# The opening of a chunked recurrence fused with two MLPs: order of the first chunk's work, and of the first loads

## The diff under test

In the first chunk, VectorE masks the scores before it takes the own sums, and makes the value pieces in the order 3, 0, 1, 2. TensorE waits for them two at a time, in all chunks, where it waited for all eight. The state update's matmuls become a function of their own: after the first up-projection for chunk 0, where they also wait for the copy of x, and at the same place as before for the others. The copy of x of chunk 0 waits for the update no longer. Of the matmuls without a use, 3 go ahead of the scores and 3 behind them. The loads of the second chunk's values and of the third chunk's r, k, w stand behind 3 and 4 weight slots, where they stood behind 6 and 9.

```diff
@@ -98,6 +98,11 @@
 def out_rows(j, hh):
 
     return HEADS[hh if j < 2 else 1 - hh]
+
+
+def value_order(c):
+
+    return (KC, 0, 1, 2) if c == 0 else range(NJ)
 
 
 def restarts(c):
@@ -421,12 +426,12 @@
                         load_slot(0)
                         load_slot(1)
                         sp.dma_start(rkw[1][:, :], rkw_in[1]).then_inc(rkw_loaded[1], 16)
-                        for n in range(2, FS):
+                        load_slot(2)
+                        sp.dma_start(vv[1][:, :], v_in[1]).then_inc(v_loaded[1], 16)
+                        load_slot(3)
+                        load_rkw(2)
+                        for n in range(4, FS):
                             load_slot(n)
-                            if n == 5:
-                                sp.dma_start(vv[1][:, :], v_in[1]).then_inc(v_loaded[1], 16)
-                            if n == 8:
-                                load_rkw(2)
                     else:
                         for n in range(FS):
                             load_slot(n)
@@ -558,7 +563,8 @@
                             wait(act, h_done, t.step(0) - FS)
                             wait(act, x_moved, moves(t.first))
                         wait(act, y_done, c + 1)
-                        wait(act, u_done, kept(c + 1))
+                        if c > 0:
+                            wait(act, u_done, kept(c + 1))
                         groups = KC if c == 0 else NJ
                         y = y_bank[:, 0:groups * C].rearrange("p (j c) -> p j c", j=groups)
                         if t.raw:
@@ -703,7 +709,7 @@
                         wait(dve, a_masked, (c + 1) * 2)
                         wait(dve, own_done, c + 1)
                         wait(dve, y_done, c)
-                        for j in range(NJ):
+                        for j in value_order(c):
                             for hh in range(2):
                                 cols = slice(j * C, (j + 1) * C)
                                 h = hh * NJ + j
@@ -813,8 +819,8 @@
                         nc.vector.memset(one_half[:, :], 0.5).then_inc(biases, 1)
                         suffixes(0)
                         queries(0)
+                        scores(0)
                         own_sums(0)
-                        scores(0)
                         add_own(0)
                         suffixes(1)
                         next_state(0)
@@ -894,7 +900,8 @@
                         b = c % 2
                         if c > 0:
                             wait_result(pe, c - 1)
-                        wait(pe, a_ready, (c + 1) * H)
+                        if c > 0:
+                            wait(pe, a_ready, (c + 1) * H)
                         wait_v(pe, c)
                         if not restarts(c):
                             wait(pe, state_ready, kept(c))
@@ -905,7 +912,10 @@
                                                      start=j % 2 == 0, stop=False, skip_group_check=True)
                         if c == 0:
                             wait(pe, v_first_loaded, 16)
-                        for j in range(KC if c == 0 else NJ):
+                        for n, j in enumerate(value_order(c)):
+                            wait(pe, a_ready, c * H + 2 * (n + 1))
+                            if c == 0 and j == KC:
+                                continue
                             cols = slice(j * C, (j + 1) * C)
                             for hh in range(2):
                                 rows = out_rows(j, hh)
@@ -918,16 +928,20 @@
                                                         a_sb[:, hh, cols], start=c > 0 and restarts(c) and j % 2 == 0, stop=True,
                                                         skip_group_check=True)
                         last.then_inc(y_done, 1)
-                        if keeps(c):
-                            wait(pe, k_nat_ready, kept(c) + 1)
-                            for j in range(NJ):
-                                to = slice(j * HP, (j + 1) * HP)
-                                for hh, rows in enumerate(HEADS):
-                                    h = slice((2 * j + hh) * HP, (2 * j + hh + 1) * HP)
-                                    last = nc.tensor.matmul(u_bank[rows, to], k_nat[:, h],
-                                                            vv[b][:, h], start=j == 0, stop=True,
-                                                            skip_group_check=True)
-                            last.then_inc(u_done, 1)
+
+                    def update(c):
+
+                        if c == 0:
+                            wait(pe, x_raw_done, 1)
+                        wait(pe, k_nat_ready, kept(c) + 1)
+                        for j in range(NJ):
+                            to = slice(j * HP, (j + 1) * HP)
+                            for hh, rows in enumerate(HEADS):
+                                h = slice((2 * j + hh) * HP, (2 * j + hh + 1) * HP)
+                                last = nc.tensor.matmul(u_bank[rows, to], k_nat[:, h],
+                                                        vv[c % 2][:, h], start=j == 0, stop=True,
+                                                        skip_group_check=True)
+                        last.then_inc(u_done, 1)
 
                     def up(s, t, f):
 
@@ -989,9 +1003,9 @@
                         wait(pe, scan_consts, 2)
                         keep_running(12)
                         transpose_keys(0)
-                        keep_running(4)
+                        keep_running(1)
                         scores(0)
-                        keep_running(12)
+                        keep_running(9)
                         finish(0)
                     for t in tiles:
                         if t.attended:
@@ -1008,6 +1022,8 @@
                             elif t.index == last1 + 1:
                                 wait_slot(pe, FS + f)
                             up(s, t, f)
+                            if chunked and s == 0:
+                                update(0)
                             if chunked and t.index == last1 + 1 and f == 6:
 
                                 wait(pe, w_reduced, 5)
@@ -1021,6 +1037,8 @@
                                         scores(c)
                                     elif stage == "finish":
                                         finish(c)
+                                        if keeps(c):
+                                            update(c)
                             if f >= 2:
                                 down(s - 2, t, f - 2)
                             elif t.index > 0:
```

## What the kernel has to compute

```python
for t in range(S):
    cur = np.einsum('bhd,bhe->bhde', u[None] * kt, vt)
    y[:, :, t] = np.einsum('bhd,bhde->bhe', rt, state + cur)
    state = wt[:, :, :, None] * state + np.einsum('bhd,bhe->bhde', kt, vt)
...
h = x @ w_in
g = np.where(pos, h, np.where(neg, 0.0, (h + beta) ** 2 / (4.0 * beta)))
x = g @ w_out                       # first MLP, beta = 1
...
h = x @ w_in
g = h * (1.0 / (1.0 + np.exp(-1.702 * h)))
out = g @ w_out                     # second MLP
```

## The kernel as it stood

| | before |
| --- | --- |
| median of 3 runs | 919.41 us |
| the profiled execution's own time | 918.34 us |
| its span | 916.5 us |
| TensorE busy | 895.9 us (98%) |
| VectorE busy | 505.7 us (55%) |
| ScalarE busy | 419.1 us (46%) |
| GpSimd busy | 119.4 us (13%) |
| granted TensorE clock, mean | 0.997 |

### One profiled run, no edit

One profiled execution on the slowest core, in us unless ns is written; L12 is line 12 of the kernel. 1 busy time (PEld: TensorE's weight loads), 2 busy tenths in 40 slices (PEclk: granted clock), 3 DMA queues, 4 the chain that ended last, 5 costly groups with the idle time before them and its releaser, 6 DMA issues.

```text
span 916.5 us, 14528 instructions
## 1 busy us (share of the span) xinstructions
PE 895.9 (98%) x5462; PEld 767.2 (84%) x5462; DVE 505.7 (55%) x894; ACT 419.1 (46%) x792; POOL 119.4 (13%) x99
## 2 busy tenths in 40 slices
PE   7799999999999999999999999999999999999996
PEld 4798999999999788888888888888888888888885
DVE  5999766776786766765355553343343333343332
ACT  3666645555555544554566632332332332333322
POOL 4534221111211221110011200000000000000000
PEclk9999999999999999999999999999999999999998
DMA  9642322323423422310053400200200200200001
GB/s 353 232 146 84 110 97 69 94 69 97 134 68 98 133 68 69 102 35 5 9 157 98 135 22 1 69 0 1 70 1 1 69 1 1 69 1 0 35 1 38
DMA packets 37533, 65.06 MB, mean 71 GB/s; under 512 B 2960, under 2 KB 26064, under 8 KB 37456
## 3 DMA queue, kind: packets, MB, share of 16 engines
q1 hardware_dynamic: 37456, 64.07, 21.3%
HBM read 52.36 MB, written 9.44 MB: 67 GB/s over the span
## 4 chain that ended last, share of the span: by engine, by line
PE 91%; DVE 1%; issue 0%; ACT 0%; DVEq 0%
PE acc L972 43%; PE hid L945 41%; PE att L888 2%; PE att L917 2%; PE att L904 1%; PE att L927 1%; PE att L874 1%; DVE w_raw_r L742 0%; DVE g_lo L774 0%; DVE att L698 0%; DVE act_r L764 0%; DVE suffix L663 0%; ACT squares L546 0%; DVE x_r L716 0%; ACT acc_out L648 0%
## 5 line engine op out<-in xcount | busy, mean ns | idle before, releaser
L945 PE MATMUL hid<-x_r,w_hi 128*128 128x512 f32 (+2 forms) x1248 | 357.5, 369 | 0.0
L945 PEld LDWEIGHTS hid<-x_r,w_hi 128*128 128x128 f32 x1248 | 229.0, 188 | 33.5
L972 PE MATMUL acc<-g_hi,w_hi 128*128 128x512 f32 (+2 forms) x624 | 236.2, 379 | 0.7 <-DVE g_lo L774 0.7
L972 PE MATMUL acc<-g_hi,w_raw_r 128*128 128x512 f32 (+2 forms) x624 | 230.3, 369 | 0.0
L972 PE MATMUL acc<-g_lo,w_hi 128*128 128x512 f32 (+2 forms) x624 | 230.1, 369 | 0.0
L945 PE MATMUL hid<-x_r,w_raw_r 128*128 128x512 f32 (+2 forms) x624 | 230.1, 369 | 0.0
L774 DVE TENSOR_TENSOR g_lo<-act_r,g_hi 128x512 fp32r<-128x512 f32 (+2 forms) x208 | 142.4, 685 | 67.7 <-PE acc L972 56.7
L575 ACT ACTIVATE g_hi<-act_r 128x512 fp32r<-128x512 f32 (+2 forms) x208 | 122.8, 590 | 115.3 <-DVE act_r L768 65.9
L768 DVE TENSOR_TENSOR act_r<-hid,act_r 128x512 f32<-128x512 f32 x96 | 66.4, 692 | 176.1 <-ACT act_r L601 176.1
L601 ACT ACTIVATE act_r<-hid 128x512 f32<-128x512 f32 x96 | 57.4, 598 | 189.7 <-PE hid L945 189.6
L596 ACT ACTIVATE act_c<-hid,one_half 128x384 f32<-128x384 f32 (+3 forms) x123 | 72.4, 588 | 156.6 <-PE hid L945 148.2
(11 more groups left out here) (76 smaller groups left out, 545.9 us busy)
## 6 DMA issues: line engine op xcount, KB each, us to landing
rkw<-in_rkw SPq DMA_DIRECT2D x23, 770.5 KB, 4.4
vv<-in_v SPq DMA_DIRECT2D x24, 640.0 KB, 4.1
w_raw<-in_weights SPq DMA_DIRECT2D x32, 384.0 KB, 5.7
x_scratch<-acc_out SPq DMA_DIRECT2D x24, 192.0 KB, 2.5
rkw<-x_scratch SPq DMA_DIRECT2D x24, 192.0 KB, 3.8
out<-acc_out SPq DMA_DIRECT2D x5, 768.0 KB, 3.7
x_r<-x_r SPq DMA_DIRECT2D x46, 48.0 KB, 2.3
out<-acc_out SPq DMA_DIRECT2D x3, 256.0 KB, 2.0
```

What stands on the lines that cost most here:

```text
L945: last = nc.tensor.matmul(h, w, x[:, kc, part, 0:t.width], start=kc == 0 and n == 0, stop=kc == KC - 1 and n == 2)
L972: last = nc.tensor.matmul(acc, w, g[:, f % WR, 0:t.width], start=f == 0 and n == 0, stop=f == FS - 1 and n == 2)
```

## Forecast, written ahead of the run

TensorE bounds the span (busy 895.9 of 916.5 us), so only its opening idle counts: copy of x 2.2 us sooner, third scan about 3, capped at 2.4, leaving 2.2 to 2.4 us. Forecast 917.1 us, range 914.8 to 919.3.

## On the chip

Run time stayed within half a per cent, down by 0.16%.

| | before | after |
| --- | --- | --- |
| median of 20 runs each | 919.15 us (917.81 to 920.86) | 917.33 us (916.04 to 919.81) |
| profiled execution's own time | 918.34 us | 919.81 us |
| its span | 916.5 us | 918.0 us |
| its mean granted TensorE clock | 0.997 | 0.993 |
| TensorE busy | 895.9 us | 898.2 us |

The ratio is 0.9984 (95% interval 0.9978 to 0.9990). The profiled execution of after is the slowest of its 20 runs, with the lowest mean clock, so its span must not be set against the other. What can be read from it is where each stretch begins and where time was lost.

What follows compares the result with a forecast made beforehand.

Steps and rivals of the forecast that it cites:

- the case within 0.3%: Whole time within 0.3% of before: chance 0.51, against 0.41 for faster and 0.08 for slower by over 0.3%.
- The opening: Chunk 0: masks in idle time at about 9.5 to 10.8 us, copy of x near 14.3 instead of 16.51 us.
- The first state update: VectorE's state update in the opening waits for the moved matmuls and comes only 0.6 us sooner.
- The third scan: VectorE's scan, after a 1.71 us input wait until 23.24 us, starts near 20.3 us, about 3 us sooner.
- A cap of 2.4 us at the third own sums: Third chunk's values reach GpSimd at 31.99 us, so these sums can hardly move by more than 2.4 us.
- The 2.2 to 2.4 us that are left: Lead remaining after the cap should reach the kernel's end, since nothing later is tied to a fixed time.
- Slots four to eight: These weight slots come about 2 us later in the load queue, but still before their use.
- The way to the other side: Later slots or VectorE's new phase against GpSimd cost more than the opening gives: 922.5 us; slower by over 0.3%, chance 0.08.

## Afterwards

### Why the prediction was right

The prediction was 917.1 us (914.8 to 919.3), and the median is 917.33 us, 1.8 us under that of before; the ratio of 0.9984 is the case within 0.3%, to which it gave 0.51. That the number came so close is in part luck. It forecast 2.3 us under a median of 919.41 us, and the change gave 1.82 us in the 20 runs beside 919.15 us, and 0.70 us in 12 further runs beside 33 of the kernel before; the range also held 919.15 us, the time without the change.

The gain comes from the loads that stand earlier in the queue; the new order of work by itself gave none. With the whole change VectorE's third scan starts at 19.86 us instead of 23.24: 1.71 us of that was a wait for the third chunk's r, k, w, and 1.58 us comes from the own sums ahead of it, which no longer wait for products of the second chunk's values. With the new order of work alone the copy of x still came 2.37 us sooner, but the scan started at 23.56 us, after waits of 1.88 us for those products and 2.27 us for its inputs, and the kernel was not faster (920.30 against 918.94 us). The loads alone moved the scan to 20.49 us; their time, 918.61 against 918.94 us, is too near to count by itself, and shows a gain (916.78 against 917.97 us, two runs) only among executions whose mean clock was 0.997 or more. Clear of noise is what the loads gave when the third chunk's values were moved up too, still without the new order of work: 917.21 against 918.87 us (ratio 0.9972, 0.9962 to 0.9983). With the new order of work added it was 915.71 us, but at a mean clock of 0.997 or more (three runs each) 915.48 against 915.35 us: no gain. Its own worth there stays open, as in the two traces the third own sums came 0.82 us sooner with it.

Point by point:

- *The opening: scores 0.7 us sooner, masks in idle time, copy of x near 14.3 us, 2.2 us sooner.* Right: scores 0.76 us sooner, copy at 14.15 us, 2.36 us sooner.
- *The first state update only 0.6 us sooner, as it now waits for the moved matmuls.* Right in kind: it starts at 16.38 us instead of 17.18, 0.80 us sooner.
- *The third scan near 20.3 us, about 3 us sooner.* Right: 19.86 us, 3.38 us sooner. VectorE does not wait for its inputs there at all. Part of this is the second own sums, whose wait of 0.69 us for GpSimd went; the prediction did not name it.
- *A cap of 2.4 us at the third own sums, set by that chunk's values.* The wait for those values is real, but this is a term that was mis-sized: the lead there was 1.40 us in an execution with the clock at its upper level up to that point, and 0.24 us in one with a stretch of lower clock ahead of it. A cap of 2.4 us fits products of 1.0 us each from 31.99 us on, as before. In the first of these executions they started at 32.54 us, 0.55 us later than before, and the second took 1.53 us instead of 1.01. In the second of these executions, and with the loads alone (a lead of 1.97 us, products from 31.79 us), VectorE did not wait for the products: ScalarE's result came late (at 34.38 and 33.28 us), and VectorE's weight split then took 1.91 and 1.27 us beside GpSimd's. With the values loaded ahead of the last three weight slots the products began at 28.90 us, the own sums came 2.75 us ahead of before, and the time fell to 915.64 us, 2.60 us under the whole change on the same chip (0.98 us where the mean clock was 0.997 or more).
- *The 2.2 to 2.4 us that are left reach the end, as nothing later is tied to a fixed time.* Half right. From ScalarE's first copy of the first tile's result on, every trace runs the same 856.4 to 856.9 us to its end, so what is gained by then is kept. But between the third own sums and that copy more was lost: the lead fell from 1.40 to 0.96 us where VectorE and GpSimd were at work on SBUF together, and then a stretch of lower clock took the rest (next point).
- *Nothing was said of the granted clock.* This is the missing step. A stretch of half clock near 45 us stands in five of the eight profiles and cost 1.5 to 1.6 us in each: between 43.65 and 49.99 us of one execution the whole change went from 0.96 us ahead of before to 0.56 us behind it. The earlier stretch, 21 to 24 us in one of two profiles of the same kernel, had cost 1.47 us by 34.38 us. In the kernel before, 18 of 33 runs had a mean clock of 0.996 or less (median 919.25 us), and the other 15 had 917.97 us. Where the mean clock was 0.997 or more the change is worth 1.6 us, below it 0.7 us (918.54 against 919.25).
- *Slots four to eight land about 2 us later but in time.* In time is right: in the trace of after no TensorE matmul waits for a DMA between 10 and 60 us. For slots four and five 2 us is too little: both moved transfers (640 and 770.5 KB) now stand ahead of them, which at the 405 GB/s of before is an estimate of 3.5 us.
- *The way to the other side: the new phase of VectorE against GpSimd costs more than it gives.* It did not come to that, but a loss of this kind, 0.9 us, is visible in one execution: VectorE's weight split took 1.91 us beside two splits of GpSimd, against 1.01 us in the trace before.

On this overlap the Trainium skill ("SBUF — State Buffer", section "Who interferes with whom") says that the port pair that VectorE and GpSimd share is an exclusive lock, not a shared bandwidth. By that rule an instruction is held up for as long as the other one still holds the pair. The trace of before agrees:

```profile
36.36 2.04 POOL L465 TENSOR_TENSOR w_raw_r<-w_raw,w_hi 128x768 fp32r<-128x768 f32 x1 [0.45 <-ACT w_hi L527]
...
37.11 2.38 DVE L663 TENSOR_TENSOR_SCAN suffix<-rkw,restart 128x516 f32<-128x516 f32 x1
```

VectorE's scan at 37.11 us took 2.38 us where one alone took 1.22, and GpSimd's split was at work until 38.40 us, so 1.29 us of overlap stand against 1.16 us of delay. So does the whole change: a scan from 43.85 us took 2.67 us, with GpSimd busy until 45.44 us, 1.59 us of overlap against 1.45 us of delay.

### What to carry to other kernels

Where engines work in program order, a chain that is cut shorter only brings its engines to the next wait sooner; follow each engine to that wait, and if it is a transfer in a saturated queue, what counts is the transfer's place in the queue. Here two transfers moved up let the lead through as far as the next one that was still at the back, and moving that one too brought another 1.0 us where the mean clock was 0.997 or more, and 2.6 us by the medians. When a change is worth less than 2 us, read the granted clock of each run before the traces are compared: two profiles of the same kernel differed by 0.8 us in span and by 1.2 us in the middle of the opening.

### What was not expected of the hardware

**The clock falls in some executions of a kernel and not in others.** In the whole change's first profile it was at its lower level (1.2 GHz) from 21 to 24 us, behind 1.75 us in which TensorE had no matmul (up to 19.34 us); in the second the same gap (up to 19.36 us) was followed by the upper level until 44 us. Before the later stretch TensorE stood idle for 2.01 us in the first profile, but the kernel before had 2.00 us idle and kept the upper level:

```profile
44.67 1.08 PE L911 MATMUL att<-r_dec,state 64*64 64x128 f32 x16 [2.01 <-issue]
...
44.90 0.67 PE L904 MATMUL att<-r_dec,state 64*64 64x128 f32 x16 [2.00 <-issue]
```

The same idle stretch lasted 2.00 to 2.01 us in six of the eight profiles: three of them fell to the lower level behind it and three did not. In the other two it lasted 2.44 and 2.45 us, and both fell. The stretches of the second profile of the whole change:

```profile
20.00:24.00 4.00, 4.00 (x41) 3.88 (x38) 3.29 (x8) 1.88 (x5) 1.19 (x1) 1.00 1.02 399
...
40.00:44.00 4.00, 1.55 (x18) 1.39 (x17) 4.00 (x12) 3.33 (x8) 3.86 (x4) 1.00 0.00 0
44.00:48.00 4.00, 4.00 (x53) 3.71 (x54) 3.51 (x4) 0.69 (x2) 1.44 (x1) 0.63 0.05 9
```

The Trainium skill ("TensorE: Matmul & The Clock Gate", section "What's actually happening") says that the gate has two states only, half and full rate, set by how busy the engine has been. The rows agree on the states: matmuls of one kind that took 0.83 us for six took 1.49 us from 22.75 us on in the first profile. That an idle stretch alone does not decide it is what the pairs above show. How often the clock falls differed between kernels (3 of 10 runs with a mean clock of 0.996 or less with the values sooner, then 3 of 6; 10 of 12 with either half of the change alone); whether the kernels cause this or chance does was not tried. If they do, part of what the change costs or gives lies in the clock, and a comparison at an equal clock leaves that part out.
